# Re-ordering a gated scan: transposes of a whole chunk first, rows turned back in six groups by half, squares on another engine

## The diff under test

In the stage functions of all engines:

- TensorE turns all four units of chunk s first. Then it gives back chunk s - 1 in six groups, three for each half, of 3, 3 and 2 tiles (3, 3 and 1 in the last chunk). A group fills one of banks 6 and 7 with tiles of one half. The first group waits for the scan of half 0 alone, the groups of half 1 for the other. In front of the first group of each chunk stand five products of a matrix of ones, 512 columns in bf16, into bank 6; nothing reads them.
- VectorE scans half 0, does the gates of units 0 and 1, scans half 1, does the gates of units 2 and 3, then a bound over both halves of a part at once, one copy, the other bound, and five more copies. A copy takes a whole group with its logits, up to 408 columns; one small addition per chunk makes the logits from the copied rows. later_constants comes ahead of the first gate.
- The squares move from GpSimd to ScalarE, two after each pair of units.
- The stores are by half: two per chunk, eight tiles of 128 columns each, so 512 bytes of a row instead of 1024.
- rowbuf grows by 512 bytes a partition. The load of expert weights that re-uses it waits for the logits too.

```diff
-            def square(s, par, j, n, hf):
-                pool.wait_ge(decay_done, units_before(s) + j * HB + hf + 1)
-                a = a_sb[:, par, hf, j * LW:j * LW + n * P]
-                pool.tensor_tensor(q_sb[:, par, hf, j * LW:j * LW + n * P], a, a, ALU.mult
-                                   ).then_inc(square_done, 1)
...
+            def store_rows(s, tiles):
+                for hf in range(HB):
+                    pool.wait_ge(row_copied, GROUPS * s + GROUPS // HB * (hf + 1) + 2)
+                    pool.dma_start(h_rows[ds(s * CW, tiles * P), hf * P:(hf + 1) * P].rearrange(
+                        "(t p) c -> p t c", p=P), rowbuf[:, 0:tiles, hf, 0:P]).then_inc(rows_stored[hf], 16)
...
+                for hf in range(HB):
+                    act.wait_ge(decay_done, u(hf) + 1)
+                    act.activation(q_sb[:, par, hf, c0:c0 + w], a_sb[:, par, hf, c0:c0 + w], ACT.Square
+                                   ).then_inc(square_done, 1)
...
-            def rows_and_logits(s, first, last):
-
-                pe.wait_ge(scan_done, 2 * s + 4)
-                for t in range(first, last):
-                    pe.wait_ge(row_free, CHUNK * s + t + 1)
...
+            def rows_and_logits(s, tiles, first, last):
+
+                for g, (hf, t0, n) in enumerate(row_groups(tiles)[first:last], first):
+                    pe.wait_ge(row_copied, GROUPS * s + g + 1)
+                    if g == 0:
+                        keep_busy(5, 6)
+                    pe.wait_ge(scan_done, 2 * s + 3 + hf)
+                    for t in range(n):
+                        mm = pe.matmul(bank(6 + g % 2)[:, t * RW:(t + 1) * RW],
+                                       h_sb[:, hf, (t0 + t) * P:(t0 + t + 1) * P], turn_gate[:, hf, :],
+                                       start=True, stop=True)
                     mm.then_inc(row_T, 1)
...
+            later_constants()
+
...
-                    dve.wait_ge(row_T, CHUNK * s)
+                    dve.wait_ge(row_T, GROUPS * (s - 1) + GROUPS // HB * (hf + 1))
...
+            def copy_rows(s, tiles, first, last):
+                for g, (hf, t0, n) in enumerate(row_groups(tiles)[first:last], first):
+                    dve.wait_ge(row_T, GROUPS * s + g + 1)
+                    if t0 == 0 and not (isinstance(s, int) and s == 0):
+                        dve.wait_ge(logits_made, s)
+                        dve.wait_ge(rows_stored[hf], 16 * s)
+                    dve.tensor_copy(rowbuf[:, t0:t0 + n, hf, :],
+                                    bank(6 + g % 2)[:, 0:n * RW].rearrange("p (t c) -> p t c", c=RW)
+                                    ).then_inc(row_copied, 1)
+
+            def logits(s, tiles):
+                dve.wait_ge(row_copied, GROUPS * (s + 1) + 2)
+                dve.tensor_tensor(L[:, ds(CHUNK * s, tiles), :], rowbuf[:, 0:tiles, 0, P:RW], rowbuf[:, 0:tiles, 1, P:RW],
+                                  ALU.add).then_inc(logits_made, 1)
```

More of the change, by code:

```diff
@@ L412, in load_folds @@
                     if i == 1:
-                        for j in range(2):
-                            sp.wait_ge(rows_stored[j], 16 * sum(len(loads(t)) > j for t in tiles_of))
+                        sp.wait_ge(logits_made, NS)
+                        for hf in range(HB):
+                            sp.wait_ge(rows_stored[hf], 16 * NS)
                     elif i > 1:
@@ L632, in stage @@
                 for j, n in loads(tiles):
-                    for hf in range(HB):
-                        unit(s, par, j, n, hf)
+                    half(s, par, j, n)
                 w = tiles * P
-                act.wait_ge(q_done, units_before(s) + HB * len(loads(tiles)))
+                act.wait_ge(q_done, 2 * (s + 1))
                 act.activation(q_sb[:, par, :, 0:w], q_sb[:, par, :, 0:w], ACT.Sqrt, scale=-0.25
@@ L808, in stage @@
             def stage(s, par, tiles):
[L809 to L816, removed]
+                for j, n in loads(tiles):
+                    for hf in range(HB):
+                        turn_inputs(s, j, n, hf)
+                if not (isinstance(s, int) and s == 0):
+                    rows_and_logits(s - 1, CHUNK, 0, GROUPS)
             chunks(pe, stage)
-            rows_and_logits(NS - 1, 0, tiles_of[-1])
+            rows_and_logits(NS - 1, tiles_of[-1], 0, GROUPS)
             def turn_keys(src, b):
@@ L1189, in scan_half @@
                                        ).then_inc(scan_done, 1)
[L1191 to L1201, removed]
-                                      both[:, :, P:P + E].rearrange("p h e -> p e h"), AX.X, ALU.add
-                                      ).then_inc(row_free, 1)
+            def copy_rows(s, tiles, first, last):
[11 more added lines that the diff above has]
+                                  ALU.add).then_inc(logits_made, 1)
             def stage(s, par, tiles):
-                units = [(j, n, hf) for j, n in loads(tiles) for hf in range(HB)]
+                (j0, n0), (j1, n1) = loads(tiles)
                 earlier = not (isinstance(s, int) and s == 0)
@@ L1209, in stage @@
                     scan_input(s - 1, 1 - par, CHUNK)
+                    scan_half(s - 1, 1 - par, CHUNK, 0)
                 for hf in range(HB):
[L1211 to L1223 removed]
+                    gate(s, par, j0, n0, hf)
+                if earlier:
+                    scan_half(s - 1, 1 - par, CHUNK, 1)
+                for hf in range(HB):
+                    gate(s, par, j1, n1, hf)
+                bound(s, par, j0, n0)
+                if earlier:
+                    copy_rows(s - 1, CHUNK, 0, 1)
+                bound(s, par, j1, n1)
+                if earlier:
+                    copy_rows(s - 1, CHUNK, 1, GROUPS)
+                    logits(s - 1, CHUNK)
             chunks(dve, stage)
```

95 lines of the change are left out of this document (39 added, 56 removed).

## What the kernel has to compute

```python
def _attn_ref(x, r_gate, i_gate, a_param):
    a_base = 1.0 / (1.0 + np.exp(-a_param))
    log_a = 8.0 * sigmoid(r_gate) * np.log(np.clip(a_base, 1e-06, 1.0 - 1e-06))
    a_t = np.exp(log_a)
    norm = np.sqrt(np.maximum(1.0 - a_t * a_t, 1e-06))
    x_gated = norm * sigmoid(i_gate) * x
    for t in range(S):
        h = a_t[:, t] * h + x_gated[:, t]
        y[:, t] = h

def _moe_ref(x, w_gate, w1, w2):
    logits = x @ w_gate           # 8 experts, each takes its N // 8 tokens in order of the logits
    ...
    out[mask] = np.maximum(x[mask] @ w1[e], 0.0) @ w2[e]
```

## Baseline

| | |
|---|---|
| median of 3 runs | 1427.37 us (1426.54 to 1428.54) |
| profiled execution, device time | 1427.51 us |
| its span | 1425.9 us |
| scan stage, from the first transpose to the last copy | 10.3 to 226.8 us |
| PE, DVE, ACT, POOL busy over the span | 1269.4, 830.0, 719.3, 462.8 us |
| mean granted TensorE clock | 0.92 of full speed |

### Its profile

One profiled execution on the slowest core, in us unless ns is written; L12 is line 12 of the kernel. 1 busy time (PEld: TensorE's weight loads), 2 busy tenths in 40 slices (PEclk: granted clock), 3 DMA queues, 4 the chain that ended last, 5 costly groups with the idle time before them and its releaser, 6 DMA issues. The chain is left out here.

```text
span 1425.9 us, 28367 instructions
## 1 busy us (share of the span) xinstructions
PE 1269.4 (89%) x9349; PEld 1186.7 (83%) x9351; DVE 830.0 (58%) x2239; ACT 719.3 (50%) x1323; POOL 462.8 (32%) x581
## 2 busy tenths in 40 slices
PE   4665656897699999999999999599999999999997
PEld 3655655685399999999999999399999999999996
DVE  5778777777756656665666666344355345335332
ACT  5545643465156766666676666144344344334332
POOL 2345340000144444444444444122222222223222
PEclk8778786656899999999999999799999999999999
DMA  6557643120122222232212221533123232111111
GB/s 221 183 180 227 197 146 100 60 89 31 36 72 91 73 70 73 75 104 74 76 68 75 75 74 43 151 104 102 44 73 102 68 103 86 60 44 39 44 44 44
DMA packets 81201, 129.14 MB, mean 91 GB/s; under 512 B 7974, under 2 KB 63919, under 8 KB 81104
## 3 DMA queue, kind: packets, MB, share of 16 engines
q1 hardware_dynamic: 61360, 73.04, 15.8%
q0 software_dynamic: 18656, 53.81, 11.8%
q10 hardware_dynamic: 1088, 1.06, 0.3%
HBM read 94.61 MB, written 35.10 MB: 91 GB/s over the span
## 5 line engine op out<-in xcount | busy, mean ns | idle before, releaser
L976 PE MATMUL ps<-xTh,w1h 128*128 128x256 f32 x1312 | 375.9, 286 | 4.2 <-issue 2.7
L980 PE MATMUL ps<-xTl,w1h 128*128 128x256 f32 x1312 | 372.4, 284 | 0.2 <-DVE xTl L1517 0.2
L977 PE MATMUL ps<-xTh,w1l 128*128 128x256 f32 x1312 | 372.1, 284 | 0.0
L1586 DVE SCALAR_TENSOR_TENSOR hidl<-ps,hidh 128x512 fp32r<-128x512 f32 x328 | 225.9, 691 | 226.7 <-ACT hidh L696 224.5
L696 ACT ACTIVATE hidh<-ps 128x512 fp32r<-128x512 f32 x328 | 195.3, 595 | 249.4 <-PE ps L980 249.4
L976 PEld LDWEIGHTS ps<-xTh,w1h 128*128 128x128 f32 x1312 | 251.9, 192 | 5.3 <-issue 3.1
L977 PEld LDWEIGHTS ps<-xTh,w1l 128*128 128x128 f32 x1312 | 252.3, 192 | 1.7
L980 PEld LDWEIGHTS ps<-xTl,w1h 128*128 128x128 f32 x1312 | 252.3, 192 | 0.6 <-DVE xTl L1517 0.4
L1013 PE MATMUL ps<-w2hl,hidh 128*128 128x512 f32 x672 | 239.0, 399 | 0.0
L997 PE MATMUL ps<-w2hl,hidh 128*128 128x264 f32 x640 | 185.1, 289 | 0.0
L999 PE MATMUL ps<-w2hl,hidl 128*128 128x264 f32 x640 | 182.1, 284 | 0.0
(11 more groups left out here) (281 smaller groups left out, 2281.8 us busy)
## 6 DMA issues: line engine op xcount, KB each, us to landing
w1st<-in_moe_w_dram SPq DMA_DIRECT2D x20, 1024.0 KB, 5.2
w2st<-in_moe_w_dram SPq DMA_DIRECT2D x19, 1024.0 KB, 5.4
xrow<-y_rows POOLq DMA_DIRECT2D x44, 258.0 KB, 3.1
arena<-in_r_gate_dram SPq DMA_DIRECT2D x19, 512.0 KB, 4.3
arena<-in_i_gate_dram SPq DMA_DIRECT2D x19, 512.0 KB, 5.5
arena<-in_x_dram SPq DMA_DIRECT2D x19, 512.0 KB, 6.3
h_rows<-w2st POOLq DMA_DIRECT2D x19, 512.0 KB, 3.7
out_dram<-yout,oi POOLq DMA_INDIRECT x86
```

Source lines behind the costliest of these rows:

```text
L976: pe.matmul(o, wh, xTh[:, hf, :], start=(hf == 0), stop=False)
L977: pe.matmul(o, wl, xTh[:, hf, :], start=False, stop=False)
L980: mm = pe.matmul(o, wh, xTl[:, hf, :], start=False, stop=(hf == HB - 1))
L1586: dve.scalar_tensor_tensor(out=hidl[:, 2 * fp:2 * fp + 2, :].rearrange("p c t -> p (c t)"), in0=bank(fp), scalar=0.0, in1=hidh[:, 2 * fp:2 ...
```

## Measured

New time over old: 0.9641, so faster.

The changed kernel takes 1376.48 us (median of 4 runs, 1372.37 to 1379.80) against 1427.57 before (4 runs), a ratio of 0.9641 with a 95% interval of 0.9613 to 0.9669. The forecast was 1374, the range 1362 to 1392. The profiled execution has a span of 1370.9 us.

What follows compares the result with a forecast made beforehand. A chain across engines, closed by unit 3 queued behind the previous chunk's rows on TensorE, set 20.5 us a chunk. Head 24.7, first period 16.2, eight of 15.2 and tail 11.3 make 173.8 against 226.8: 1374 us, range 1362 to 1392.

Steps and rivals of the forecast that it cites:

- the knot: In the old chunk's chain: slow bounds delay the copy, unit 3's transposes queue behind the rows on TensorE; period 20.5 us.
- The walk: One chunk in the new order, instruction by instruction: 14.6 us at full clock, set by VectorE, then TensorE's last three groups.
- The clock: TensorE in the chunks: half level for a tenth of the time, making the period 15.2 us instead of 14.6.
- my rule: TensorE's half-level share of time adds that share of the distance from 14.6 us to 21.7, its work at 1.2 GHz.
- rival 4: TensorE's clock falls in most chunks despite the products of ones: periods of 18 to 21 us, 1397 to 1421; chance 0.08.
- rival 5: TensorE stays at 1.2 GHz for good: 21.7 us a chunk, 1432 us, slower than before; chance 0.03.
- The products of ones: On TensorE before each chunk's first group: 1.2 us for five at full clock, hidden under VectorE's gates and bounds.
- my own signs of being wrong: Transposes wait for loads, clock averages under 0.85, or copy 0 waits for group 0 behind the products of ones.
- Rival 1: DMA becomes the bound: runs cost the same whatever their length, a period of 16 us, 1381 us; chance 0.10.
- Head and tail: Stage ends: first input at 24.7 us instead of 29.4, first period 16.2, tail 11.3 instead of 13.3.
- The sum: Whole stage: 24.7 + 16.2 + 8 x 15.2 + 11.3 = 173.8 us against 226.8, 53.0 less.
- rival 3: The stretch of transposes drops TensorE's clock each chunk, products bring it back: period 17.5 us, 1392 us; chance 0.10.

## Afterwards

### Why the prediction was right, point by point

**The bounding chain.** The rows were read rightly up to the wait, but I took TensorE's queue for the knot and named GpSimd's squares only for their slowness. The runs show a second queue with the same fault, and VectorE's row order makes a third. The change leaves all three, so the forecast did not suffer; that part of it is luck. A forecast for TensorE's order alone, made by the same reading, missed by 31 us.

**The walk.** It put a chunk at full clock at 14.6 us. The chunk from 135.46 took 14.56, but it stands outside the loop; in the loop it is 15.2. This was the mis-sized term. Beside the walk's times: the first scan starts 2.7 after the input (2.34 expected), the second at 6.2 (5.8), the second bound ends at about 11.3 (11.1), and the rest takes 3.9 (3.5). The first 0.4 is the mask. I took input and mask from a row in which a gate followed the mask; now the scan follows it and waits for it (0.29 before 106.75). The other 0.4 lies in the rest, which takes 3.7 in the chunk outside the loop; what adds to it in the loop stays open. The other terms hold: a copy of 408 columns takes 0.58, 0.5 start to start, a bound 0.69, 0.6 start to start, two squares 1.15.

**The clock.** The time at half level was put too low and its price too high, and the two cancelled. I had the half level in a tenth of the time and a pause of 2 us before unit 2's x. The pause is 3.0 to 3.3 in the loop, 2.5 in the last chunk; the clock falls behind it in four chunks of the loop and once in the last, and its mean of 0.93 means half level for a seventh of the time. By my rule, a share of the distance to 21.7, a seventh would cost 1.0 us a chunk. The four chunks of the loop with a fall take 16.4 on average against 15.2, and the last one 14.95 against 14.24 in the run with doubled stores, where it had no fall: some 5.2 us in all, for 8 x 0.6 = 4.8 forecast. The direction was right: far from rival 4's periods of 18 and over, and from rival 5's.

**The products of ones.** I let them hide behind gates and bounds. They do at full clock; in a chunk with a fall they don't, and copy 0 waits for group 0. That was one of my own signs of being wrong, and it came true in five of nine chunks, at 0.5 to 1.0 us each. I did not ask what the products are worth. Taking them away changes nothing that the median can tell.

**DMA.** Rival 1 is refuted by a DMA share of 0.97 without loss. Stores with 512-byte runs cost little more than those with 1 KB. The queue that carries them has these rows, the first over 25 to 165 us of the changed kernel (packets, MB, share of the stretch), to be set beside q0 in the earlier trace rows:

```profile
q1 hardware_dynamic: 26530, 26.34, 58.4%
q0 software_dynamic: 2379, 8.70, 20.8%
```

That is 0.208 x 140 / 8.70 = 3.3 us a megabyte, against 0.154 x 21 / 1.05 = 3.1 before. That agrees with the Trainium skill, "DMA: Bandwidth & Descriptors", Specifications, which gives 512 bytes as the smallest run at full rate.

**Head and tail.** The input starts at 24.96 (24.7 expected). The constants ended at 14.3 instead of 16.0: the two slowest of them had been slow beside GpSimd's squares. Before, and then after:

```profile
26.47 1.04 POOL L472 TENSOR_TENSOR arena<-arena 128x512 f32<-128x512 f32 x1 [5.74 <-ACT arena L626]
26.49 1.06 DVE L1139 TENSOR_SCALAR valid<-valid,at 128x8 f32<-128x8 f32 x1
```

```profile
13.17 0.23 DVE L1142 TENSOR_SCALAR valid<-valid,at 128x8 f32<-128x8 f32 x1
...
14.49 0.69 DVE L1159 SCALAR_TENSOR_TENSOR arena<-arena,ps 128x512 f32<-128x512 f32 x1 [0.23 <-DVE place L1147]
```

That gave nothing, since ScalarE was the later one. The first period took 14.6 instead of 16.2, as the clock was full again from 26.3 on, and the tail 10.6 instead of 11.3. Together these two gave back 2.3 of the 3.8 us by which the other eight periods are longer (125.4 us for 121.6, a mean of 15.7 for 15.2).

**The sum.** 175.5 us up to the end of the stage, against 173.8 forecast: 0.3 more from the head, 3.8 more from the eight periods, 1.6 less from the first and 0.7 less from the tail, rounded. The median came out at 1376.5 for 1374, closer than the terms were, as they cancel in part. VectorE is busy 13.7 of 15.6 us a chunk, not 12.5 of 15.2: the walk counted from start to start, the profile counts whole durations, which overlap.

**The rule on transposes.** I kept the rule of the Trainium skill that the prediction names as rival 3 with a chance of 0.10. In the three chunks above that run at 1.00 from end to end, 32 transposes in a row don't lower the clock, and periods of 17.5 did not come. In all the falls that I looked at closely, a pause stands ahead.

### What to carry to other kernels

When work of one stage waits behind work of another in an in-order queue, look for the same pattern in every engine's queue before pricing the repair: here a new order on TensorE gave 3 us, the squares on another engine 15, and both together 41, with a third such queue still in place on VectorE. A pause moves when instructions are moved; put it in front of work that has slack, for the clock may fall behind it and what follows pays. An instruction whose hand-over was hidden by its neighbour, as the mask's was by a gate, shows its price when the neighbour moves. Products that only keep TensorE busy should be tried against none, and placed off the path.

### What the runs showed that I had not expected

- TensorE's clock fell from full behind pauses of 2.5 to 3.3 us, 0.1 to 1.3 us after work had begun again, and was back 3.3 to 3.5 us later, in which the engine never stopped. It did so in five of nine chunks. Of two chunks with nearly the same pause, 2.96 before 93.16 and 3.28 before 109.73, the one with the shorter had the fall, so the length of the pause alone doesn't decide; what else does, these runs don't show.
- The same square of 128x512 on GpSimd takes 1.03 us alone and 2.1 on average beside scans; an instruction of VectorE on 8 columns took 1.06 us beside such a square and 0.23 without.
- DMA engines that were busy 97 per cent of the time made loads land 2 us later and the kernel no slower, as nearly every transfer was asked for long before its use.
